# Turning out two groups' attention results ahead of the newest groups' softmax, at the end of the first batch

**Profile.** One profiled execution on the slowest core, in us unless ns is written; L12 is line 12 of the kernel. 1 busy time (PEld: TensorE's weight loads), 2 busy tenths in 40 slices (PEclk: granted clock), 3 DMA queues, 4 the chain that ended last, 5 costly groups with the idle time before them and its releaser, 6 DMA issues.

```text
span 580.4 us, 10095 instructions
## 1 busy us (share of the span) xinstructions
PE 545.0 (94%) x3244; PEld 437.9 (75%) x3245; DVE 321.3 (55%) x526; ACT 290.7 (50%) x478; POOL 129.3 (22%) x191
## 2 busy tenths in 40 slices
PE   3877999999999999999999999989999999999984
PEld 3366786888877788878888888867888888888763
DVE  4578866666676645655456666575544221247520
ACT  5478556677676645644444565236344222246410
POOL 4584232223222221200000000012332121232120
PEclk9899999999999979999999999999999999999997
DMA  9779962533352332323424820219726211127110
GB/s 236 113 179 258 262 146 69 137 105 105 87 160 86 89 83 61 86 82 101 145 73 173 309 63 0 73 26 357 307 67 259 77 54 36 36 73 276 54 31 12
DMA packets 88748, 71.80 MB, mean 124 GB/s; under 512 B 34439, under 2 KB 71303, under 8 KB 88712
## 3 DMA queue, kind: packets, MB, share of 16 engines
q1 hardware_dynamic: 85112, 63.21, 37.2%
q0 software_dynamic: 2560, 7.61, 3.7%
q10 hardware_dynamic: 1040, 0.52, 0.3%
HBM read 64.63 MB, written 7.08 MB: 124 GB/s over the span
## 4 chain that ended last, share of the span: by engine, by line
PE 81%; DVE 7%; ACT 4%; issue 4%; DMA 2%; SPq 1%; DVEq 0%; POOL 0%; ACTq 0%; POOLq 0%
PE ps L1206 68%; PE ps L1200 5%; PE ps L1399 2%; PE ps L1284 2%; PE ps L1264 1%; PE ps L1273 1%; DMA qst<-in_q_dram 1%; SPq L315 1%; DVE w1s L1150 1%; PE ps L1240 1%; DVE gf L935 1%; DMA vwin<-vsum 1%; DVE sc L853 1%; ACT g_hi L671 1%; DVE kT L825 1%
## 5 line engine op out<-in xcount | busy, mean ns | idle before, releaser
L1206 PE MATMUL ps<-wo_hi,g_hi 128*128 128x512 f32 x192 | 78.4, 408 | 0.0
L1206 PE MATMUL ps<-xhi,wi_hi 128*128 128x512 f32 x192 | 77.1, 402 | 1.1 <-DVE xlo L843 1.1
L1206 PE MATMUL ps<-w1s,xs_hi 128*128 (+1 forms) x240 | 75.6, 396 | 1.0 <-DVE xs_lo L1043 1.0
L1206 PE MATMUL ps<-xhi,wi_lo 128*128 128x512 f32 x192 | 75.9, 395 | 0.0
L1206 PE MATMUL ps<-xlo,wi_hi 128*128 128x512 f32 x192 | 75.7, 394 | 0.0
L1206 PE MATMUL ps<-wo_hi,g_lo 128*128 128x512 f32 x192 | 75.2, 392 | 0.0
L1206 PE MATMUL ps<-wo_lo,g_hi 128*128 128x512 f32 x192 | 74.8, 390 | 0.0
L887 DVE TENSOR_TENSOR wo_lo<-wo,wo_hi 128x512 fp32r<-128x512 f32 x48 | 42.9, 893 | 24.8 <-ACT wo_hi L624 23.6
L935 DVE TENSOR_TENSOR gf<-ps,sig 128x512 f32<-128x512 f32 x48 | 33.2, 691 | 37.7 <-ACT sig L663 37.6
L1206 PE MATMUL ps<-w_hi,hT_hi 128*128 (+1 forms) x120 | 49.5, 413 | 3.9 <-DVE hT_lo L1048 3.2
L937 DVE TENSOR_TENSOR g_lo<-gf,g_hi 128x512 fp32r<-128x512 f32 x48 | 33.6, 699 | 33.4 <-ACT g_hi L671 33.4
(11 more groups left out here) (197 smaller groups left out, 991.1 us busy)
## 6 DMA issues: line engine op xcount, KB each, us to landing
wi<-in_moe_w_in_dram SPq DMA_DIRECT2D x48, 256.0 KB, 3.2
wo<-in_moe_w_out_dram SPq DMA_DIRECT2D x48, 256.0 KB, 2.7
over_xhi<-in_moe_w_dram SPq DMA_DIRECT2D x10, 1024.0 KB, 7.0
over_xlo<-in_moe_w_dram SPq DMA_DIRECT2D x20, 512.0 KB, 6.8
vwin<-in_v_dram SPq DMA_DIRECT2D x20, 192.0 KB, 3.9
qst<-in_q_dram SPq DMA_DIRECT2D x12, 256.0 KB, 5.1
vst<-in_v_dram SPq DMA_DIRECT2D x6, 512.0 KB, 7.8
x_rows<-x SPq DMA_DIRECT2D x12, 256.0 KB, 3.3
```

Source lines behind the costliest of these rows:

```text
L1206: last = pe.matmul(dst, lhs[x], rhs[y], start=start and i == 0, stop=stop and i == 2)
```

**Old kernel.**

- time, median of 3 (lowest to highest): 585.34 us (584.55 to 587.72)
- the profiled execution's own time / its span: 582.26 / 580.4 us
- busy: TensorE, VectorE, ScalarE, GpSimd: 545.0, 321.3, 290.7, 129.3 us
- stretch 44.00 to 50.70: TensorE, VectorE, ScalarE busy: 3.92, 6.13, 5.54 of 6.70 us
- stretch 50.70 to 55.00: TensorE, VectorE, ScalarE busy: 4.21, 3.79, 3.95 of 4.30 us

**Reference program.**

```python
# attention: a window of +-16 keys and 24 block summaries (keys by max, values by mean)
scores_all = np.concatenate([scores_l_m, scores_s], axis=-1)
a = np.exp(scores_all - np.max(scores_all, axis=-1, keepdims=True))
a = a / (np.sum(a, axis=-1, keepdims=True) + 1e-09)
attn_out = np.matmul(a, v_all)                     # B, H, S, D = 2, 8, 768, 64
x = attn_out.transpose(0, 2, 1, 3).reshape(B * S, H * D)
# feed-forward
h = x @ w_in                                       # 512 -> 2048
x = (h * (1.0 / (1.0 + np.exp(-1.702 * h)))) @ w_out
# eight routed experts, one for each token
idx = np.argmax(x @ w_gate, axis=1)
out[idx == e] = gate * (np.maximum(x[idx == e] @ w1[e], 0.0) @ w2[e])
```

**Patch.** In round 10 TensorE now makes the contexts of both group 6 and group 7; before, group 7's came at the head of round 11. ScalarE writes both high parts in round 10, behind the turned weights and ahead of that round's exponentials; before, both came at the head of round 11. VectorE moves three low parts: group 5's to the head of round 10, ahead of the scores, and those of groups 6 and 7 to the head of round 11, ahead of its scores, the earlier round's sum and the maximum.

```diff
 # ScalarE
                 if i == FAST - 2:
                     split_out(0)
-                if i >= 5:
+                if 5 <= i < FAST - 1:
                     context_high(i - 5, 5 + (i - 5) % 2)
-                if i == FAST - 1:
-                    context_high(DEEP - 1, 6)
                 if i >= 3:
                     turned_weights(i - 3, 3 + (i - 3) % 2)
+                if i == FAST - 2:
+                    context_high(DEEP - 2, 5)
+                    context_high(DEEP - 1, 6)
                 if i % 2 == 0 and i + 2 < FAST:
                     query(i // 2 + 1, 0)
                 exponent(i)
 # VectorE
             for i in range(FAST):
+                if i == FAST - 2:
+                    context_low(i - 5, 5 + (i - 5) % 2)
+                if i == FAST - 1:
+                    context_low(DEEP - 2, 5)
+                    context_low(DEEP - 1, 6)
                 score(i, 1, 0)
-                if i == FAST - 1:
-                    context_low(i - 5, 5 + (i - 5) % 2)
-                    maximum(i)
-                    context_low(DEEP - 1, 6)
                 if i >= 1:
                     total(i - 1)
-                if i < FAST - 1:
-                    maximum(i)
+                maximum(i)
                 if i >= 1:
                     guarded(i - 1)
-                if 5 <= i < FAST - 1:
+                if 5 <= i < FAST - 2:
                     context_low(i - 5, 5 + (i - 5) % 2)
 # TensorE
-                if i == FAST - 1:
-                    pe.wait_ge(xlo_ok, i - 5)
-                    context(i - 4, 5 + (i - 4) % 2)
                 scores(i, 1, 0)
                 if i >= 3:
                     after(pe, pt_ok, i - 4)
                     turn_weights(i - 3, 3 + (i - 3) % 2)
-                if 4 <= i < FAST - 1:
+                if i == FAST - 2:
+                    pe.wait_ge(xlo_ok, i - 5)
+                    context(i - 4, 5 + (i - 4) % 2)
+                    pe.wait_ge(xlo_ok, DEEP - 2)
+                    context(DEEP - 1, 6)
+                if 4 <= i < FAST - 2:
                     after(pe, xlo_ok, i - 5)
                     context(i - 4, 5 + (i - 4) % 2)
```

**Outcome.** Run time stayed within half a per cent, up by 0.48%.

The changed kernel takes 587.65 us (median of 22 runs, 583.30 to 591.68) against 584.81 us (22 runs, 581.97 to 588.84): a ratio of 1.0048, 95% interval 1.0027 to 1.0070. Five more rounds of the same pair on another occasion gave 1.0034 (0.9998 to 1.0069). So it is slower by some three tenths to half a per cent, though the second interval alone would allow no change.

What follows compares the result with a forecast made beforehand. At the end of the first batch a chain through VectorE and ScalarE, not TensorE's arithmetic, was taken to bound the kernel. Second step from 55.0 to about 56.2, earlier start lost, no work removed: about 1.2 us longer, 586.4 us, range 584.6 to 588.2.

Steps and rivals of the forecast that it cites:

- The scores of round 10 start near 46.8.: Head of round 10 on VectorE: group five's low part waits for ScalarE's high part, so scores start near 46.8, not 45.45.
- The first feed-forward step starts some 0.7 us earlier.: TensorE, end of first batch: the last low part comes forward, so the first feed-forward matmul can start some 0.7 us earlier.
- The earlier start is lost in the wait for the second step's weights.: TensorE ahead of the second feed-forward step: it waits longer for VectorE's weight split, which loses the earlier start.
- The last maximum starts 1.1 us later and the second step 1.2 us later.: Round eleven's maximum on VectorE starts near 50.8 instead of 49.66; TensorE's second feed-forward step moves from 55.0 to about 56.2.
- The sum is about 1.2 us longer.: Whole kernel: earlier start lost, no work removed, about 1.2 us longer, 0.2%; chance of staying within 0.5% 0.88.
- The strongest way to a clearly slower time: Next rounds: the delay meets late keys and values and grows to some 4 us, 589.5 us; slower by over 0.5%: 0.08.

**Why the prediction was right, and what its sum left out.**

The forecast was about 1.2 us longer, within half a per cent. The time rose by 2.84 us in the first comparison (ratio 1.0048, 1.0027 to 1.0070) and by 1.65 +- 0.39 us where executions of equal granted clock are compared. Direction and mechanism were right; the sum was too short. That the ratio stayed under half a per cent was luck in part: 1.0048 is just inside, and its interval reaches beyond.

The main cause is VectorE's order in round 10. The low part of group 5 stands ahead of the round's scores, and VectorE waits there 0.92 us for ScalarE's high part; the scores start 1.34 us later. The maximum that ScalarE's last exponentials wait for starts 1.32 us later, and behind them follow in program order the weight split and the first sigmoid. With that one low part moved alone this maximum was 0.68 us late, since VectorE had 0.57 us of idle time ahead of the last scores and the moved low part no longer ran there; with the two low parts ahead of the last scores alone it was 0.28 late, and that didn't reach the second step. Together they use up the idle time and make 1.32. With that one low part put back the second feed-forward step started as in the kernel before (11.33 us after the maximum of round 9, against 11.35 before and 12.36 changed), and the time was -0.17 +- 0.38 us against before. With VectorE's list put back and the other two engines as changed it was +0.17 +- 0.59; with VectorE's list alone changed it was +1.77 +- 0.53.

- *The scores of round 10 start near 46.8.* Right: 46.96 in a trace that ran 0.17 us late.
- *The first feed-forward step starts some 0.7 us earlier.* Too much: 0.44. VectorE's split of the output weights ahead of the low parts took 1.01 us, 0.80 before, which is 0.21 of the missing 0.26.
- *The earlier start is lost in the wait for the second step's weights.* Right: that wait grew from 0.27 to 1.73 us. With the low part put back the first step even started 1.31 us earlier than before, and the time didn't fall.
- *The last maximum starts 1.1 us later and the second step 1.2 us later.* 1.32 and 1.01 us: close, the mechanism as told.
- *The sum is about 1.2 us longer.* This is the term that was mis-sized (the 586.4 us given are 1.1 over the 585.34 of before). It took the second step's delay as the end's delay. Behind it VectorE's subtraction for the low part of the activations meets GpSimd's additions, which wait for a DMA: it took 1.01 us in the kernel before, 0.69 in one profile of the changed one and 1.77 in another, and at the seventh feed-forward step the delay was 0.74 us in the one and 1.76 in the other. Over many executions the end was 1.65 us late; that these collisions are all of the difference to 1.01 isn't shown.
- *What the sum couldn't have.* The 22 runs of the change had a mean granted clock of 0.9743, against 0.9777 in 57 other executions of the kernel before; at 3.76 us for each 0.010 that is about 1.3 us of the 2.84 (an estimate). In a second set of the same kernel the clock was 0.9799, no lower than before. Whether the change costs clock stays open; two variants, with the last scores ahead of the low parts of groups 6 and 7, show a way, a pause of 2.2 and 2.3 us ahead of the first step and half clock in it, but no profile of the change itself does.
- *The strongest way to a clearly slower time* was a delay that grows in the next rounds to 4 us. It grew in one profile, by the collision just named, to 1.76 us, not to 4.

How far the second half of VectorE's move, the last scores behind two low parts, adds to the loss isn't settled. With that half alone undone the last maximum came 1.0 us earlier than in the change and the time was still +1.55 +- 0.43 us; with the first half alone done it was +0.99 +- 0.45. In the profiles of both the first feed-forward step came 0.68 us late and ran in part at half clock, which it didn't in the change.

**What to carry to other kernels.**

An operation moved to the head of an engine's list takes its producer's lateness with it: before moving it, look when its input lands, since everything behind it in program order waits too. Starting the big engine earlier is worth nothing while its next step hangs on the same side engine; read the wait ahead of the second step, not of the first. And where executions differ by 8 us with the granted clock, compare stages from a common event and times at equal clock, or a gain or loss of 1 us can't be seen.

**What the hardware showed that was not expected.**

The granted clock fell to half in a stretch in which the profile has TensorE busy without a gap: in the kernel before from 210 to 217 us (8.00 of 8.00 us busy in the row for 210 to 218, and 6.00 of 6.00 in the 6 us ahead of it), at a cost of 3.1 us. In the Trainium skill, TensorE: Matmul & The Clock Gate, section "What's actually happening", the slow state belongs to an idle engine; by the profile's busy time this row doesn't agree. But what TensorE did just ahead of the fall were 32 matmuls of eight columns each, which the kernel has twice. The first row is of the kernel before, the other two of the changed one:

```profile
207.20 3.96 PE L1399 MATMUL ps<-wg,x2T 128*128 128x8 f32 x32
```

```profile
208.13 3.63 PE L1402 MATMUL ps<-wg,x2T 128*128 128x8 f32 x32
...
366.66 3.64 PE L1402 MATMUL ps<-wg,x2T 128*128 128x8 f32 x32
```

In the changed kernel the first 32 kept the full clock (1.00 from 210 to 218) and the second were followed by the fall at 370. In the eight profiles a fall begins inside these matmuls, or within 1 us behind them, in 11 of 16 places. Why it comes in one execution and not in another, and whether such an engine counts as idle in the Trainium skill's sense, no run here shows.

One VectorE subtraction of two SBUF tiles of 128x512 took 0.69, 1.01 or 1.77 us, by how it fell against a GpSimd addition of 1.29 us. Where it came 0.27 us ahead and took 0.69, the addition took 1.58.
